# Attention scores in three f32r passes over split q and k

## What was changed

`qS` and `kS` become f32r tiles in `VK` (free after the last `sp` word). ScalarE now writes the rounded part of both q and k, and VectorE then writes the rest, product minus rounded part, to spare places (`rest_q`, `rest`, part of `GQ`, part of `VK`). A score is the sum of three passes: rounded q with rounded k, the rest of q with rounded k, rounded q with the rest of k; the third is cut at key 384, where the rest of k lies in two places. The heads alternate within a pass. The gate logits get a tile and a semaphore of their own. The words of `BATCH` stand in a new order.

```diff
-BATCH = """v3 v4 u1 kw0+ v5 u2 D0+ u3 vend u4 u5 S0+ sp0.0 sp0.1 O0+ kw1+ sig+ kw2+ D1+ sp1.0 S1+ sp1.1 sp2.0 D2+ O1+ sp2.1
...
-gated6 kw4+ sp7.0 sp7.1 D4+ O3+ vc0 q0.0 kw5+ S4+ q0.1 D5+ O4+ k0.0 xt0+ S5+ k0.1 gated7 vc1 O5+ vc2 vc3 xt1+ vc4 xt2+
-score0 vc5 score1 q1.0 gates q1.1 xt3+ k1.0 xt4+ xt5+ score2 score3 evict0.0 turn0.0 k1.1 evict1.0 score4 turn1.0
...
+BATCH = """v3 kw0+ u1 kw1+ v4 v5 u2 D0+ u3 vend u4 u5 S0+ sp0.0 sp0.1 O0+ kw2+ D1+ gated0 sp1.0 S1+ sig+ sp1.1 gated1 u6 sp2.0
...
+gated4 sp7.1 vc0 S4+ xt0+ gated5 xt1+ kw5+ k0.0 O4+ gated6 D5+ q0.0 vc1 gated7 S5+ xt2+ q0.1 O5+ vc2 vc3 score0 vc4
+xt3+ score1 vc5 score2 gates q1.0 k0.1 k1.0 xt4+ q1.1 xt5+ score3 evict0.0 turn0.0 k1.1 turn2.0 evict2.0 pv0 score4
...
-        qS = late[:, 0:2 * S].rearrange("p (e n) -> p e n", e=2)
-        kS = late[:, 2 * S:4 * S].rearrange("p (e n) -> p e n", e=2)
+        VKf = VK[:, :, :].rearrange("p a n -> p (a n)")
+        qS, kS = [VKf[:, j * 2 * S:(j + 1) * 2 * S].rearrange("p (e n) -> p e n", e=2) for j in range(2)]
+        rest0 = VKf[:, 4 * S:6 * S].rearrange("p (j n) -> p j n", j=2)
+        rest = sb("rest", [P, HF], f32r)
...
+        def rest_of(j, p, hf):
+
+            if p == 0:
+                return rest0[:, j, hf * HF:hf * HF + HF]
+            if hf:
+                return GQ[:, (6 + j) * HF:(7 + j) * HF]
+            return rest[:, :] if j else rest_q[:, :]
...
-                    act.activation(vg[:, t, :], ring_bank("vc", b, t)[:, 0:EV + E], ACT.Copy).then_inc(vc_ready, 1)
-                if name == "q":
+                    act.activation(lg[:, t, :], ring_bank("vc", b, t)[:, EV:EV + E], ACT.Copy).then_inc(lg_ready, 1)
+                    act.activation(vg[:, t, :], ring_bank("vc", b, t)[:, 0:EV], ACT.Copy).then_inc(vc_ready, 1)
+                if name in ("q", "k"):
                     hf, p = at
...
+                    dst = (qS if name == "q" else kS)[:, p, hf * HF:hf * HF + HF]
+                    act.activation(dst, ring_bank(name, b, hf, p)[:, 0:HF], ACT.Copy,
+                                   scale=QSCALE if name == "q" else 1.0).then_inc(q_hi if name == "q" else k_hi, 1)
...
+                    if name == "q":
+                        hf, p = at
+                        dve.wait_ge(q_hi, QN[b, hf, p])
+                        if (hf, p) == (0, 1):
+                            for r in range(2):
+                                wait(dve, out_st[r], 16 * b * NC // 2)
+                        V.scalar_tensor_tensor(rest_of(0, p, hf), ring_bank("q", b, hf, p)[:, 0:HF], QSCALE,
+                                               qS[:, p, hf * HF:hf * HF + HF].bitcast(f32), ALU.mult, ALU.subtract).then_inc(q_ready, 1)
                     if name == "k":
                         hf, p = at
-                        dve.wait_ge(ring_full, ring_at("k", b, hf, p))
-                        V.tensor_copy(kS[:, p, hf * HF:hf * HF + HF], ring_bank("k", b, hf, p)[:, 0:HF]).then_inc(k_ready, 1)
+                        dve.wait_ge(k_hi, QN[b, hf, p])
+                        V.tensor_tensor(rest_of(1, p, hf), ring_bank("k", b, hf, p)[:, 0:HF],
+                                        kS[:, p, hf * HF:hf * HF + HF].bitcast(f32), ALU.subtract).then_inc(k_ready, 1)
...
-                def part(e, c0, c1):
-                    return mm(scores_of(x, e)[:, c0:c1], qS[HD * e:HD * e + HD, p, i * P:i * P + P],
-                              kS[HD * e:HD * e + HD, p, c0:c1], stop=(c1 < w))
+                own = slice(i * P, i * P + P)
+                rest_q = rest_of(0, p, hf)[:, i * P - hf * HF:i * P - hf * HF + P]
+
+                def part(c0, c1):
+
+                    for n in range(3):
+                        for e in c0:
+                            rows = slice(HD * e, HD * e + HD)
+                            q_ = rest_q[rows, :] if n == 1 else qS[rows, p, own]
+                            for h in range(2 if n == 2 else 1):
+                                lo, hi = (max(c0[e], h * HF), min(c1[e], h * HF + HF)) if n == 2 else (c0[e], c1[e])
+                                if lo < hi:
+                                    k_ = rest_of(1, p, h)[rows, lo - h * HF:hi - h * HF] if n == 2 else kS[rows, p, lo:hi]
+                                    y = mm(scores_of(x, e)[:, lo:hi], q_, k_, start=(n == 0), stop=(n == 2 and hi == c1[e] < w))
+                    return y
 
                 if w <= 512:
-                    part(0, 0, w)
-                    part(1, 0, w)
+                    part({0: 0, 1: 0}, {0: w, 1: w})
                 else:
-                    part(1, 0, w - 512).then_inc(side_done, 1)
-                    part(0, 0, 512)
-                    part(1, w - 512, w)
+                    part({1: 0}, {1: w - 512}).then_inc(side_done, 1)
+                    part({0: 0, 1: w - 512}, {0: 512, 1: w})
                     pe.wait_ge(side_done, SIDE[b, x])
-                    part(0, 512, w)
+                    part({0: 512}, {0: w})
                 for e in range(2):
                     y = mm(scores_of(x, e)[:, w - P:w], identb[:, :], causal[:, :], start=False, stop=True)
```

More of the change, by code:

```diff
@@ L82 @@
 sp3.0 sp3.1 gated1 sp4.0 S2+ sp4.1 gated2 u6 gated3"""
-BATCH = """v3 v4 u1 kw0+ v5 u2 D0+ u3 vend u4 u5 S0+ sp0.0 sp0.1 O0+ kw1+ sig+ kw2+ D1+ sp1.0 S1+ sp1.1 sp2.0 D2+ O1+ sp2.1
-gated0 sp3.0 S2+ sp3.1 gated1 gated2 sp4.0 gated3 u6 sp4.1 sp5.0 gated4 D3+ O2+ sp5.1 u7 sp6.0 kw3+ gated5 S3+ sp6.1
-gated6 kw4+ sp7.0 sp7.1 D4+ O3+ vc0 q0.0 kw5+ S4+ q0.1 D5+ O4+ k0.0 xt0+ S5+ k0.1 gated7 vc1 O5+ vc2 vc3 xt1+ vc4 xt2+
-score0 vc5 score1 q1.0 gates q1.1 xt3+ k1.0 xt4+ xt5+ score2 score3 evict0.0 turn0.0 k1.1 evict1.0 score4 turn1.0
[L89 to L94, removed]
+BATCH = """v3 kw0+ u1 kw1+ v4 v5 u2 D0+ u3 vend u4 u5 S0+ sp0.0 sp0.1 O0+ kw2+ D1+ gated0 sp1.0 S1+ sig+ sp1.1 gated1 u6 sp2.0
+sp2.1 D2+ O1+ sp3.0 u7 S2+ sp3.1 kw3+ sp4.0 O2+ D3+ kw4+ sp4.1 gated2 sp5.0 S3+ gated3 sp5.1 sp6.0 sp6.1 sp7.0 O3+ D4+
+gated4 sp7.1 vc0 S4+ xt0+ gated5 xt1+ kw5+ k0.0 O4+ gated6 D5+ q0.0 vc1 gated7 S5+ xt2+ q0.1 O5+ vc2 vc3 score0 vc4
+xt3+ score1 vc5 score2 gates q1.0 k0.1 k1.0 xt4+ q1.1 xt5+ score3 evict0.0 turn0.0 k1.1 turn2.0 evict2.0 pv0 score4
+evict1.0 keep0 turn1.0 evict3.0 score5 evict3.1 turn3.0 turn2.1 evict2.1 pv1 keep1 turn3.1 evict3.2 score6 turn3.2 pv2
+keep2 evict4.0 score7 evict5.0 turn4.0 turn4.1 pv3 turn5.0 evict4.1 evict5.1 turn5.1 keep3 evict6.0 score8 evict5.2
+turn6.0 evict6.1 turn5.2 score9 turn6.1 evict7.0 evict7.1 turn7.0 pv4 evict7.2 keep4 score10 turn7.1 evict8.0 turn8.0
+pv5 keep5 score11 turn7.2 pv6 turn9.0 turn8.1 keep6 pv7 turn9.1 evict9.0 keep7 evict9.1 evict8.1 turn9.2 evict10.0 pv8
+keep8 evict9.2 turn10.0 v0+ out2 out4 pv9 ship2 ship4 keep9 v1+ out3 pv10 turn11.0 ship3 keep10 evict11.0 v2+ out5
+pv11 ship5 out1 ship1 u0+ out0 keep11 ship0"""
 def step(word, b):
@@ L201, in build @@
         GQ = sb("GQ", [P, 2 * ND * HF], f32r)
-        qS = late[:, 0:2 * S].rearrange("p (e n) -> p e n", e=2)
-        kS = late[:, 2 * S:4 * S].rearrange("p (e n) -> p e n", e=2)
-        vg = late[:, 2 * NC * DU - NC * (EV + E):2 * NC * DU].rearrange("p (t n) -> p t n", t=NC)
+        VKf = VK[:, :, :].rearrange("p a n -> p (a n)")
+        qS, kS = [VKf[:, j * 2 * S:(j + 1) * 2 * S].rearrange("p (e n) -> p e n", e=2) for j in range(2)]
+        rest0 = VKf[:, 4 * S:6 * S].rearrange("p (j n) -> p j n", j=2)
+        rest = sb("rest", [P, HF], f32r)
+        vg = late[:, 6 * S:6 * S + NC * EV].rearrange("p (t n) -> p t n", t=NC)
         low = late[:, 2 * NC * DU:]
@@ L242, in build @@
         ones = RU[P - BH:P, 0:3 * S // 2].bitcast(bf16).rearrange("p (a n) -> p a n", a=3)
+        with nc.sbuf_tensor("rest_q", [P, HF], f32r) as rest_q:
+            pass
         outb = sb("outb", [P, 2, DM])
@@ L267, in build @@
         lx, wins = sb("lx", [P, NC, E]), sb("wins", [P, NC, E])
-        lg = vg[:, :, EV:EV + E]
+        lg = sb("lg", [P, NC, E])
         lm, ls = sb("lm", [P, NC]), sb("ls", [P, NC])
@@ L309, in build @@
         exp_table = sem("exp_table")
+        lg_ready, q_hi, k_hi = sem("lg_ready"), sem("q_hi"), sem("k_hi")
         lx_ready, lexp_ready, lchain = sem("lx_ready"), sem("lexp_ready"), sem("lchain")
@@ L670, in _ @@
                     act.wait_ge(ring_full, ring_at("vc", b, t))
-                    act.activation(vg[:, t, :], ring_bank("vc", b, t)[:, 0:EV + E], ACT.Copy).then_inc(vc_ready, 1)
-                if name == "q":
+                    act.activation(lg[:, t, :], ring_bank("vc", b, t)[:, EV:EV + E], ACT.Copy).then_inc(lg_ready, 1)
+                    act.activation(vg[:, t, :], ring_bank("vc", b, t)[:, 0:EV], ACT.Copy).then_inc(vc_ready, 1)
+                if name in ("q", "k"):
                     hf, p = at
-                    act.wait_ge(ring_full, ring_at("q", b, hf, p))
-                    act.activation(qS[:, p, hf * HF:hf * HF + HF], ring_bank("q", b, hf, p)[:, 0:HF], ACT.Copy,
-                                   scale=QSCALE).then_inc(q_ready, 1)
```

(6 more changed lines are left out.)

## The computation

```python
def _moe2_ref(x, w_gate, wq, wk, wv, wo):          # x: (4, 768, 320)
    scale = 1.0 / np.sqrt(Hd)                      # Hd = 64, E = 4
    logits = x @ w_gate
    ...                                            # w: softmax over each token's top 2 logits
    for e in range(E):
        q, k, v = x @ wq[e], x @ wk[e], x @ wv[e]
        scores = scale * (q @ k.transpose(0, 2, 1))
        scores = np.where(causal, -1000000000.0, scores)
        scores = scores - scores.max(-1, keepdims=True)
        a = np.exp(scores)
        a /= a.sum(-1, keepdims=True) + 1e-09
        ye = a @ v @ wo[e]
        ...                                        # out += w of this expert x ye, where it was chosen
```

## Baseline

| | |
|---|---|
| median of three runs (587.75 to 596.32) | 592.7 us |
| the profiled execution, its span | 595.0 us, 592.8 us |
| TensorE (PE) busy, share of the span | 569.0 us, 96% |
| its weight loads (PEld, beside the matmuls) | 475.9 us, 80% |
| VectorE (DVE) | 339.7 us, 57% |
| ScalarE (ACT) | 233.0 us, 39% |
| GpSimd (POOL) | 227.6 us, 38% |
| TensorE's granted clock, mean | 0.997 of 2.4 GHz |

### One profiled run, no edit

How to read it: one execution, slowest core, us unless ns; L and a number is a source line. 1 busy time by engine, 2 the same in 40 slices (tenths; PEclk the granted TensorE clock), 3 DMA queues, 4 the chain that set the end, 5 groups by cost and what they waited for, 6 DMA issues and landing times.

```text
span 592.8 us, 16242 instructions
## 1 busy us (share of the span) xinstructions
PE 569.0 (96%) x6842; PEld 475.9 (80%) x6842; DVE 339.7 (57%) x818; ACT 233.0 (39%) x517; POOL 227.6 (38%) x340
## 2 busy tenths in 40 slices
PE   0899899999999999999999999999999999999997
PEld 0356689999877789999967789999967789998675
DVE  7459778555476456565476456665576353223761
ACT  2634337111466344211466345212356342213652
POOL 6103413423368220533368211433268311212771
PEclk9999999999999999999999999999999999999999
DMA  8636523132110011122220012121000010000001
GB/s 287 191 106 181 139 82 84 43 84 68 35 65 2 34 35 49 49 74 69 46 68 2 23 44 51 47 57 39 2 1 1 24 45 1 0 1 2 1 1 67
DMA packets 39303, 32.63 MB, mean 55 GB/s; under 512 B 28800, under 2 KB 35584, under 8 KB 39104
## 3 DMA queue, kind: packets, MB, share of 16 engines
q1 hardware_dynamic: 36720, 24.71, 15.4%
q10 hardware_dynamic: 2512, 6.89, 3.3%
HBM read 27.07 MB, written 4.52 MB: 53 GB/s over the span
## 4 chain that ended last, share of the span: by engine, by line
PE 92%; DMA 3%; ACT 2%; DVE 1%; issue 1%; ACTq 0%; POOL 0%; SPq 0%; POOLq 0%
PE tb L941 39%; PE sA L941 29%; PE ob L941 9%; PE sB L941 8%; PE tb L1126 6%; DMA OT<-in_wout_t 2%; ACT RU L694 1%; DVE nmax L874 1%; PE tb L1040 1%; ACT pt L684 0%; PE sA L1040 0%; DMA AR<-in_i_gate 0%; ACTq L565 0%; ACTq L608 0%; POOL Y L519 0%
## 5 line engine op out<-in xcount | busy, mean ns | idle before, releaser
L941 PE MATMUL tb<-w_hi,VK 128*128 128x384 f32 x288 | 79.6, 342 | 0.0
L941 PEld LDWEIGHTS tb<-w_hi,VK 128*128 128x128 f32 x288 | 52.7, 188 | 1.0 <-issue 0.3
L508 POOL TENSOR_TENSOR KVN<-KVN,ecol 128x320 f32<-128x320 f32 x24 | 19.4, 808 | 84.0 <-DMA KVN<-in_kvN 77.6
L941 PE MATMUL tb<-w_lo,VK 128*128 128x384 f32 x144 | 48.5, 337 | 0.0
L874 DVE TENSOR_REDUCE nmax<-sA 128x1 f32<-128x640 f32 (+3 forms) x48 | 32.0, 708 | 18.5 <-PE sA L941 18.5
L534 POOL TENSOR_TENSOR rstd<-ve,mhalf 128x1 f32<-128x1 f32 x24 | 13.8, 574 | 74.4 <-DVE ve L839 74.3
L550 POOL TENSOR_SCALAR rr<-rs 128x2 f32<-128x2 f32 x48 | 10.7, 223 | 74.8 <-DVE wins L817 39.2
L552 POOL TENSOR_TENSOR rr<-rr,mone 128x2 f32<-128x2 f32 x48 | 34.1, 710 | 4.0
L830 DVE BATCH_NORM_STATS2 bst<-pt 128x6 f32<-128x512 f32 x24 | 16.6, 692 | 31.8 <-ACT pt L641 31.8
L860 DVE TENSOR_TENSOR tb<-tb,bias 128x384 f32<-128x384 f32 x24 | 13.6, 565 | 36.2 <-PE tb L941 35.1
L541 POOL TENSOR_TENSOR GS<-RU,GS 128x384 fp32r<-128x384 f32 x16 | 16.5, 1030 | 41.2 <-ACT GS L667 41.2
(11 more groups left out here) (231 smaller groups left out, 1630.7 us busy)
## 6 DMA issues: line engine op xcount, KB each, us to landing
qkT<-in_qkT SPq DMA_DIRECT2D x48, 160.0 KB
KVN<-in_kvN SPq DMA_DIRECT2D x24, 320.0 KB, 4.4
stage<-in_weights ACTq DMA_DIRECT2D x10, 384.0 KB, 4.2
out<-outb SPq DMA_DIRECT2D x24, 160.0 KB, 1.8
Y<-in_oN SPq DMA_DIRECT2D x3, 960.0 KB, 5.1
late<-in_wcat ACTq DMA_DIRECT2D x1, 1158.0 KB, 11.9
Y<-in_oN ACTq DMA_DIRECT2D x1, 960.0 KB, 9.8
OT<-in_wout_t ACTq DMA_DIRECT2D x1, 768.0 KB, 12.8
```

The lines of the kernel that those rows point to most:

```text
L508: pool.tensor_tensor(kN[:, r, :, :], kN[:, r, :, :], wcol, ALU.mult).then_inc(kw_ready, 1)
L941: return nc.tensor.matmul(out, lhsT, rhs, start=start, stop=stop, **kw)
```

## Forecast, written ahead of the run

TensorE was taken to bound the kernel, busy 96% of the span. Score steps save 7.5 us, less 1 to 2 us for weight loads and the third pass, with nothing for copies or order: 586.5 us, range 576 to 602.

## Measured

Run time went down by 0.67%.

The changed kernel takes 588.02 us (median of 22 runs, 584.26 to 592.76) against 591.38 us for the kernel before (22 runs, 587.75 to 596.45). The ratio is 0.9933 with a 95% interval of [0.9909, 0.9957], so about 4 us are saved, between 2.5 and 5.4. The profiled execution of the changed kernel has a span of 588.0 us.

A forecast was written before the change was run, and what follows sets the result against it.

The forecast's parts named there:

- the likeliest case: Whole kernel: time within 2% of before, chance 0.65; faster by over 2% had 0.20, slower 0.15.
- three f32r passes with the two heads side by side: Score steps on TensorE: 1.32 ns a column for the pair against 1.67 in plain f32, 0.35 ns less.
- The feared case: Score steps: the two heads' f32r instructions not side by side, 2.64 ns a column, 21 us more, 614 us; slower, chance 0.15.
- the price of narrow pieces: Score steps: 1 to 2 us off for six weight loads instead of four and the cut third pass; narrow pieces may cost more.
- gross gain of 7.5 us: All score steps on TensorE: 0.35 ns saved on each of 21504 columns, 7.5 us.
- the extra copies: VectorE and ScalarE: a few more copies should not count; VectorE's added step before the score was counted as nothing.
- the new order had little to win: Order of batch words: little to win, as TensorE's idle time is only 24 us in all.
- TensorE's time counts nearly one for one: Whole kernel: what the change takes away or adds on TensorE, busy 96% of the span, counts nearly one for one.

## Looking back

### Why the prediction was nearly right, and where it was off

The forecast was 586.5 us, about 1% faster, with the likeliest case inside 2%. Measured were 588.02 us, a ratio of 0.9933 [0.9909, 0.9957].

**The main cause.** The 48 score steps became shorter on TensorE, which bounds the kernel: together they take 41.69 us in place of 45.96, 4.3 us less. The stretch from the first product of the mixing layer (the second layer) to the end became 3.3 us shorter. Of these 3.3 us the new order of words brings 1.2 by itself: with the order alone and plain f32 scores the stretch fell from 497.08 to 495.85 us (whole kernel 0.9963 [0.9930, 0.9996]). The passes and their copies bring the other 2.1; the rest of their 4.3 us went into TensorE's waits, most of them for a PSUM bank that k's last half holds longer. With the old order the same passes left the stretch where it was (497.17 us, whole kernel 0.9976 [0.9941, 1.0011]). So as the kernel was changed it needed both halves; with k's copies on another engine the passes gain in the old order too (494.61 us).

**Right: three f32r passes with the two heads side by side cost less than plain f32.** The forecast was 1.32 ns a column for the pair against 1.67. From w = 256 to w = 512 the step grew by 0.90 - 0.55 = 0.35 us for 256 columns, 1.35 ns a column. The feared case, that the heads' f32r streams run one after the other (614 us), did not come: one pass of both heads over 384 columns takes 0.18 us. The Trainium skill states ("FP8 and Floating Point Precision", section "TensorE Precision Notes") that true FP32 makes four passes through the array. The 1.67 ns a column before, for two heads side by side, agrees roughly: four times the 0.44 ns of an f32r column is 1.76.

**Off: the price of narrow pieces.** Of a gross gain of 7.5 us, 1 to 2 us were taken off for extra weight loads and for the third pass's cut at key 384; 3.2 us went. Little of that is the cut: left out for one pair of heads, it moved only the 768-key step, by 0.05 us. Most is in the steps with short pieces: at w = 640 and w = 128 the eight steps each fell short by 0.18 and 0.10 us, 2.3 us together. There 128 columns of f32r take about 0.11 us when they follow one another on the same half of the array, twice what their columns need. At w = 128 a step even rose from 0.42 to 0.48 us, with three instructions of a head in place of two, and at 640 it fell by 0.04 us where 0.22 was forecast. The trace points to the weight loads, which start 0.11 us apart there, each 0.06 us ahead of its matmul: a 128-column piece whose weights had been loading behind a longer piece was followed after 0.06 us. No run tested the loads alone.

**Wrong: nothing was counted for the extra copies.** The prediction said that VectorE, busy 57%, has room, and that a few more copies on VectorE and ScalarE should not matter. VectorE did have room; what failed is that it left out when ScalarE would come to its copy. It also looked for the price at the score that needs the rest of k; it came at the transposes that need the bank. The change gave the first copy of k to ScalarE; in the old order, at the place that matters, ScalarE was busy with exponentials and VectorE was idle for 1.78 us. Against the kernel before, TensorE's idle time there rose by 2.9 us, 2.2 of it the wait for the rest of k, its transposes took 0.7 us longer and its other products 0.7: all that the passes had saved. With both copies of k put on VectorE the stretch fell by 2.56 us in the old order and by 1.69 us in the new one, with the score steps unchanged. About 1 us of idle time stays in the old order; it is TensorE waiting for ScalarE's copies of the transposed exponentials, and what brought it is not shown.

**Wrong: that the new order had little to win.** It was judged by TensorE's idle time before, 24 us, most of it at the start. By itself the order was worth 1.2 us; with the passes in place it was worth 497.17 - 493.79 = 3.4 us, and with k on VectorE still 494.61 - 492.10 = 2.5 us.

**Partly luck.** The forecast took 6.2 us off and the stretch fell by 3.3. The short pieces cost about 2 us more than was allowed for, and the passes lost 2.2 us in waits that were counted as nothing; the order's 1.2 us, not forecast either, gave half of that back. And the time from which the forecast started, a median of three runs, lay 1.3 us above the median of 22: from 591.38 us the same sum gives 585.2, further from the 588.02 measured.

**Too strong: that TensorE's time counts nearly one for one.** With the third pass left out the score steps fell by a further 10.6 us and the stretch by only 6.1; 2.5 us came back in the transposes and 1.8 us as idle time, waits for the exponentials and for the rest of k. The first 4.3 us did not all count either: in the new order the passes as written kept 2.1 us of them, and 3.75 us with both copies of k on VectorE.

### What to carry to other kernels

When a copy out of PSUM becomes two, ask which engine is idle at the moment the bank fills, not which is less busy on average; the bank's next user pays for the wrong choice. Cost a pass by its pieces: long f32r pieces go by their columns, but 128-column pieces in a row took 0.11 us each here, so three narrow f32r passes can cost more than plain f32 (0.48 us against 0.42 at w = 128). And try a new schedule together with the change it was made for, and each alone: here the order alone gave 1.2 us and the passes alone nothing, and both gave 3.3.

### What was not expected of the hardware

The start of an execution varies by more than the whole effect. Up to the first mixing product all kernels run the same words, yet the first mixing product starts at 93.03 us in the profiled run before, 91.47 in the changed kernel, 87.18 with the passes in the old order and 86.64 with the new order alone. The same two plain-f32 products of the composition, in the kernel before and then with the passes in the old order, by TensorE's timeline:

```profile
28.77 2.07 PE L941 MATMUL tb<-late,OT 128*128 128x512 f32 x2
```

```profile
28.52 1.02 PE L965 MATMUL tb<-late,OT 128*128 128x512 f32 x2
```

They take twice as long in one run as in the other. A view by windows prints a granted clock of 1.00 for this stretch in both, but that is no reading in the kernel before: the trace's clock records begin only at 35.42 us there, at 31.98 in the changed kernel, 23.13 with the passes in the old order and 23.54 with the new order alone, each with the full clock, and time without a record is printed as 1.00. In each trace a product of this form takes 1.06 to 1.22 us before the first record and 0.59 to 0.70 behind it. So until then TensorE ran, by its times, at the lower of its two levels, 1.2 GHz in place of 2.4. An estimate from these records: the full clock came 35.42 - 23.13 = 12.3 us later in the kernel before than with the passes in the old order, and at half speed that costs 6.1 us; its first mixing product came 5.85 us later. Between the changed kernel and the passes in the old order the same sum gives 4.4 us, and 4.29 were measured. In all four TensorE was busy without a gap from 19.0 to 19.3 us on until the clock rose; why it rose at different times stays open.

The mean granted clock of a run (0.997 before) leaves this slow start out. Runs of one and the same kernel spread over 8.7 us (587.75 to 596.45); whether the start makes most of that is not shown, since only one execution of each kernel has a trace. A fixed event behind the start makes traces comparable: from there on kernels with the same order of words agree to 0.01 us in the output products, which no edit touches, and to 0.8 us in everything else.
